# Value sums on quarter columns, means copied by two engines, and an earlier last part of h in a fused attention and mixture-of-experts kernel

### Which function is being tuned?

```python
k_sum = k.reshape(B, H, nb, block, D).max(axis=3)        # B 2, H 8, S 768, D 64, block 32, nb 24
v_sum = v.reshape(B, H, nb, block, D).mean(axis=3)
scores_l = scale * (q @ k.T), masked to |i - j| < 16
scores_s = scale * (q @ k_sum.T) + log(block)
a = softmax(concatenate([scores_l, scores_s]))
x = (a @ concatenate([v, v_sum])) as 1536 tokens x 512
h = maximum(maximum(x @ w1, x @ w2), x @ w3)             # 512 -> 768
x = h @ w_out                                            # 768 -> 512
skip = x @ w_skip; e_idx = argmax(x @ w_gate)            # 8 experts
out = x, plus gate * (relu(x @ e_w1[e]) @ e_w2[e]) where skip > 0   # 512 -> 1024 -> 512
```

### What does the change do?

There are four edits in one.

1. `sum_values(j)` is four matmuls instead of one, one for each pair, with 24 columns of weights and 128 moving columns. Pair p writes rows 32p to 32p+23 of bank 1, columns 0 to 127: the four use the four quarters of the array's columns. The selector shrinks to 24 + 20 columns. All of `sum_values(2)` to `sum_values(5)` now stand between `scores(3)` and `turn_probs(1)`.
2. `place_means` is split: ACT copies pairs 0 and 1 (around `turned_probs(1)` and ahead of `exps(3)`), DVE copies pairs 2 and 3 (ahead of `invert(3)`). Each pair has a semaphore of its own, `mean_placed`. `vsum_placed` counts the second batch only, and `load_all_values` waits for `v_nat_summed` instead.
3. The values of steps 1 and 3 write bank 4, those of all other steps bank 3 (`out_of`), so the values of steps 1 to 4 wait for the x_lo of one step earlier than before.
4. In a step with no unit ahead of the softmax (the fourth of a group, for groups 0 to 4), `hidden_hi(gr, 5)` and `hidden_lo(gr, 5)` come first, ahead of `exps(g + 1)` on ACT and of `mask_max(g + 1)` on DVE. In the last group they stay at unit 18.

```diff
@@ -107,7 +107,7 @@
         k_w = place("k_w", [P, KWS, QUAD, KC])
         v_w = place("v_w", [KC, RING, QUAD, P])
-        v_sel = place("v_sel", [P, P + VT * QUAD - QUAD - (P - KC)])
+        v_sel = place("v_sel", [P, NSUM + (VT - 1) * QUAD])
         k_all = [place(f"k_all{i}", [P, KEYS]) for i in range(PPB)]
@@ -218,8 +218,8 @@
         ps_probs_t = bank[2][:].rearrange("p (t n) -> p t n", t=QUAD)
         ps_vsum = bank[2]
-        ps_sums = bank[1][0:KC]
-        ps_out = bank[3][:, 0:GT]
+        ps_sums = [bank[1][32 * p:32 * p + NSUM, 0:P] for p in range(PPB)]
+        ps_outs = [bank[i][:, 0:GT] for i in (3, 4)]
         ps_turn = bank[4][:, 0:2 * P].rearrange("p (k n) -> p k n", k=2)
@@ -252,6 +252,7 @@
+        mean_placed = [sem(f"mean_placed{p}") for p in range(PPB)]
@@ -324,6 +325,10 @@
             return ps_ring[(UNITS * gr + n) % len(ps_ring)]
 
+        def out_of(g):
+
+            return ps_outs[g % 2 if g < PPB else 0]
+
         def third(t):
@@ -354,7 +359,7 @@
             def load_all_values(p):
                 i = p - PPB
-                sp.wait_ge(vsum_placed, PPB)
+                sp.wait_ge(v_nat_summed, 1)
                 at_least(sp, v_halved, i - 1)
@@ -466,12 +471,15 @@
             def sum_values(j):
 
+
                 if j % 2 == 0:
...
                     pe.wait_ge(v_sel_in, 16)
                 first = (VT - 1 - j) * QUAD
-                mm = pe.matmul(ps_sums, v_sel[:, first:first + KC], v_nat[:, j, :], start=j == 0, stop=j == VT - 1)
+                for p in range(PPB):
+                    mm = pe.matmul(ps_sums[p], v_sel[:, first:first + NSUM], v_nat[:, j, p * P:(p + 1) * P],
+                                   start=j == 0, stop=j == VT - 1)
                 if j == VT - 1:
@@ -479,14 +487,14 @@
                 pe.wait_ge(vsum_made, p - PPB + 1)
                 at_least(pe, probs_t_copied, g)
-                at_least(pe, vsum_placed, p)
+                at_least(pe, vsum_placed, p - PPB)
                 pe.transpose(ps_vsum[0:KC, 0:P], vsum_w[:], ident[:]).then_inc(vsum_t_done, 1)
...
                 at_least(pe, probs_t_copied, g)
                 if g in SUM_TURN:
-                    pe.wait_ge(vsum_placed, SUM_TURN[g] + 1)
+                    pe.wait_ge(vsum_placed, SUM_TURN[g] - PPB + 1)
                 for i in range(QUAD):
@@ -494,13 +502,16 @@
 
                 p, c = pair_of(g)
-                pe.wait_ge(vsum_placed, p + 1)
+                if p < PPB:
+                    pe.wait_ge(mean_placed[p], 1)
+                else:
+                    pe.wait_ge(vsum_placed, p - PPB + 1)
                 pe.wait_ge(v_in[g % RING], 16 * (g // RING + 1))
                 pe.wait_ge(probs_t_copied, g + 1)
-                at_least(pe, x_lo_done, g)
+                at_least(pe, x_lo_done, g if g > PPB else g - 1)
                 for i in range(QUAD):
                     for h in range(2):
-                        mm = pe.matmul(ps_out[h * D:(h + 1) * D, i * QT:(i + 1) * QT],
+                        mm = pe.matmul(out_of(g)[h * D:(h + 1) * D, i * QT:(i + 1) * QT],
                                        v_w[:, g % RING, i, h * D:(h + 1) * D],
@@ -610,11 +621,9 @@
             turn_probs(0)
             scores(3)
-            sum_values(2)
-            sum_values(3)
+            for j in range(2, VT):
+                sum_values(j)
             turn_probs(1)
-            sum_values(4)
-            sum_values(5)
             values(0)
@@ -729,7 +738,7 @@
                 if gr >= XS:
                     act.wait_ge(unit_done, UNITS * (gr - XS) + UPS)
-                act.copy(x_hi[:, gr % XS, g % PPB, :], ps_out).then_inc(x_hi_done, 1)
+                act.copy(x_hi[:, gr % XS, g % PPB, :], out_of(g)).then_inc(x_hi_done, 1)
 
@@ -741,9 +750,8 @@
 
                 act.wait_ge(v_nat_summed, 1)
-                act.copy(v_w[KW:KC, p, :, :],
-                         ps_sums[KW:KC, p * P:(p + 1) * P].unsqueeze(1).to_broadcast([NSUM, QUAD, P])
-                         ).then_inc(vsum_placed, 1)
+                act.copy(v_w[KW:KC, p, :, :], ps_sums[p].unsqueeze(1).to_broadcast([NSUM, QUAD, P])
+                         ).then_inc(mean_placed[p], 1)
 
@@ -764,6 +772,8 @@
                 for n in parts[0]:
                     unit(gr, n)
+                if not parts[0]:
+                    hidden_hi(gr, KF - 1)
                 if g + 1 < STEPS:
@@ -787,7 +797,7 @@
                 if n in TURNS and gr > 0:
                     tail(gr - 1, TURNS.index(n))
-                if n == UPS:
+                if n == UPS and gr == GROUPS - 1:
                     hidden_hi(gr, KF - 1)
@@ -808,16 +818,14 @@
             turned_probs(0)
             exps(2)
+            place_means(0)
             turned_probs(1)
+            place_means(1)
             exps(3)
-            place_means(0)
-            place_means(1)
             x_high(0)
             turned_probs(2)
-            place_means(2)
             x_high(1)
             first_weights_high(0)
-            place_means(3)
             turned_probs(3)
@@ -898,6 +906,12 @@
                                  ksum[:, p, :].unsqueeze(1).to_broadcast([P, QUAD, NSUM])).then_inc(k_placed, 1)
 
+            def place_means(p):
+
+                dve.wait_ge(v_nat_summed, 1)
+                dve.tensor_copy(v_w[KW:KC, p, :, :], ps_sums[p].unsqueeze(1).to_broadcast([NSUM, QUAD, P])
+                                ).then_inc(mean_placed[p], 1)
+
             def mask_max(g):
@@ -921,7 +935,7 @@
                 gr = g // PPB
                 dve.wait_ge(x_hi_done, g + 1)
-                dve.tensor_tensor(x_lo[:, gr % XS, g % PPB, :], ps_out,
+                dve.tensor_tensor(x_lo[:, gr % XS, g % PPB, :], out_of(g),
                                   x_hi[:, gr % XS, g % PPB, :].bitcast(F32), ALU.subtract).then_inc(x_lo_done, 1)
@@ -936,6 +950,8 @@
             def step(g):
                 gr, parts = ffn_of(g)
+                if not parts[0]:
+                    hidden_lo(gr, KF - 1)
                 if g + 1 < STEPS:
@@ -1001,6 +1017,8 @@
             place_keys(5)
             invert(2)
+            place_means(2)
+            place_means(3)
             invert(3)
@@ -1337,8 +1355,8 @@
             mask[odd, :, var, :KW] = np.where(near, 0.0, -1.0e9)
     mask[..., KW:] = np.log(BLOCK)
-    v_sel = np.zeros((P, KC + (VT - 1) * QUAD), f)
-    v_sel[np.arange(P), KC - QUAD + np.arange(P) // BLOCK] = 1.0 / BLOCK
+    v_sel = np.zeros((P, NSUM + (VT - 1) * QUAD), f)
+    v_sel[np.arange(P), NSUM - QUAD + np.arange(P) // BLOCK] = 1.0 / BLOCK
     consts = {
```

### What does the profiler show before the change?

How to read it: one execution, slowest core, us unless ns; L and a number is a source line. 1 busy time by engine, 2 the same in 40 slices (tenths; PEclk the granted TensorE clock), 3 DMA queues, 4 the chain that set the end, 5 groups by cost and what they waited for, 6 DMA issues and landing times.

```text
span 520.0 us, 9745 instructions
## 1 busy us (share of the span) xinstructions
PE 466.0 (90%) x3417; PEld 397.7 (76%) x3418; DVE 209.0 (40%) x509; ACT 178.8 (34%) x463; POOL 64.8 (12%) x79
## 2 busy tenths in 40 slices
PE   2889979999999999999999923798999999999984
PEld 1479959997997999799899812576777777778753
DVE  5466743452433234233212177447222222222471
ACT  2666623333343332343221114435222222222360
POOL 0200032220001000000000001011111111111111
PEclk9989989999999999999999965999999999999998
DMA  8993311610301130200020117917311111111000
GB/s 286 314 322 123 100 60 36 192 56 27 108 26 36 45 106 27 97 1 1 12 85 1 41 51 278 379 49 248 127 40 40 40 40 40 40 40 36 22 16 2
DMA packets 20671, 46.71 MB, mean 90 GB/s; under 512 B 3628, under 2 KB 7468, under 8 KB 20640
## 3 DMA queue, kind: packets, MB, share of 16 engines
q1 hardware_dynamic: 18240, 40.04, 23.0%
q0 software_dynamic: 2400, 6.24, 3.6%
HBM read 37.94 MB, written 9.96 MB: 92 GB/s over the span
## 4 chain that ended last, share of the span: by engine, by line
PE 77%; DVE 8%; ACT 5%; issue 5%; DMA 3%; DVEq 1%; SPq 1%; ACTq 0%; POOL 0%; POOLq 0%
PE bank L559 30%; PE pair L689 15%; PE bank L679 12%; PE bank L574 8%; PE bank L503 3%; PE bank L671 2%; PE pair L462 2%; PE bank L601 2%; PE bank L491 1%; DMA e_raw<-experts_dram 1%; ACT probs L723 1%; DMA rows<-x_rows,index_next 1%; DVE e_lo L1042 1%; PE bank L474 1%; DVE w_lo L934 1%
## 5 line engine op out<-in xcount | busy, mean ns | idle before, releaser
L559 PE MATMUL bank<-x_hi,w_hi 128*128 128x256 f32 x432 | 128.0, 296 | 1.1 <-DVE w_lo L934 0.8
L559 PE MATMUL bank<-x_hi,w_lo 128*128 128x256 f32 x432 | 122.8, 284 | 0.0
L559 PE MATMUL bank<-x_lo,w_hi 128*128 128x256 f32 x432 | 122.7, 284 | 0.0
L559 PEld LDWEIGHTS bank<-x_hi,w_hi 128*128 128x128 f32 x432 | 83.2, 193 | 5.2 <-issue 2.2
L559 PEld LDWEIGHTS bank<-x_lo,w_hi 128*128 128x128 f32 x432 | 83.4, 193 | 0.0
L559 PEld LDWEIGHTS bank<-x_hi,w_lo 128*128 128x128 f32 x432 | 83.2, 193 | 0.0
L689 PE MATMUL pair<-e_hi,u_hi 128*128 128x512 f32 x112 | 47.9, 428 | 4.6 <-DVE u_lo L1188 3.5
L1188 DVE TENSOR_TENSOR u_lo<-bank,u_hi 128x512 fp32r<-128x512 f32 x28 | 19.3, 690 | 80.9 <-ACT u_hi L848 80.9
L679 PE MATMUL bank<-e_hi,r_hi 128*128 128x512 f32 x112 | 46.8, 418 | 3.7 <-DVE e_lo L1042 2.1
L1232 POOL TENSOR_TENSOR probs<-probs,rowinv 128x480 f32<-128x480 f32 x24 | 23.7, 987 | 208.6 <-DVE rowinv L919 208.6
L723 ACT ACTIVATE probs<-probs,negmax 128x120 f32<-128x120 f32 x96 | 36.8, 386 | 24.8 <-DVE negmax L912 24.8
(11 more groups left out here) (158 smaller groups left out, 727.9 us busy)
## 6 DMA issues: line engine op xcount, KB each, us to landing
e_raw<-experts_dram SPq DMA_DIRECT2D x24, 512.0 KB, 5.5
w_raw<-ffn_w_dram SPq DMA_DIRECT2D x7, 768.0 KB, 10.7
v_w<-v_dram SPq DMA_DIRECT2D x24, 192.0 KB, 2.6
k_all<-k_all_dram SPq DMA_DIRECT2D x8, 400.0 KB, 4.8
q_t<-q_dram SPq DMA_DIRECT2D x24, 128.0 KB, 3.6
x_rows<-y_rows SPq DMA_DIRECT2D x12, 256.0 KB, 2.6
out_dram<-y_rows SPq DMA_DIRECT2D x12, 256.0 KB, 2.7
v_nat<-v_nat_dram SPq DMA_DIRECT2D x3, 512.0 KB, 7.3
```

Source lines behind the costliest of these rows:

```text
L559: mm = pe.matmul(ring_of(gr, n)[:, 0:GT], w_parts[a][:, f, (w * KD + k) * P:(w * KD + k + 1) * P], x_parts[c][:, gr % XS, k, :], start=i = ...
```

### How long did it take before?

| | us |
|---|---|
| median of 3 runs | 521.23 |
| the profiled execution | 521.78 |
| its span | 520.0 |
| PE busy (share of the span) | 466.0 (90%) |
| DVE busy | 209.0 (40%) |
| ACT busy | 178.8 (34%) |
| POOL busy | 64.8 (12%) |
| first product of the feed-forward (L559) starts at | 30.25 |
| last product of the feed-forward (L574) starts at | 298.66 |

### What did the forecast say?

PE, busy 90% of the span, was the bound, so gains come from its waits or slow stretches. Start 3.8, last part of h 3.3, clock 1.6 and minus 0.5 make 8.2 us: 521.23 to 513.0 us, range 511.0 to 516.8.

### What happened to the run time?

Run time went down by 1.7%.

The changed kernel takes 512.14 us (median of 4, 511.78 to 512.84), the kernel before 520.92 us beside it: 8.8 us less, ratio 0.9833 with a 95% interval of 0.9816 to 0.9850. The forecast was 513.0 us and 8.2 us less. The profiled execution took 511.78 us. First three rows of its page: the span, the busy times, and the granted clock in 40 slices.

The account below looks back on a forecast made before the run.

Parts of the forecast that it names:

- The sums: Value sums on PE: eight overlapping records take 0.32 us fast, 0.54 slow; rival, quarters stream in turn, chance 0.13.
- The start: Before the feed-forward's first product: shorter sums, new order and second bank bring that product 3.8 us earlier.
- a choice between 4.4 and 3.2: Start gain: 4.4 us if the clock rises during the sums, 3.2 if it stays low throughout; 3.8 taken.
- the walk behind the 4.4: Step-by-step working of the start: sums end at 17.35 us, first product starts at 25.85 instead of 30.25.
- I had DVE decide: End of the start: DVE's list, ending in x_lo 3 at 25.8 us, sets the first product at 25.85.
- Means on two engines: Means 2 and 3 on DVE, 0.6 us each, lie under its wait for step 3's exponentials; uncovered, 1.2 us added.
- The last part of h: Sixth part of the down product, groups 0 to 3: converting it first gains 3.3 us, bounds 2.1 and 4.7.
- the new wait of values: Group 0: after the down product, values wait 1.4 us for the copy of turned probabilities, leaving 1.2 us gain.
- The clock: Low-clock stretches: 1.6 us gained near 75 us, 0.5 us lost at the start.
- The dip near 75 us: Slow products after group 0's idle stretch: loss of 1.6 us expected to go; rival that it stays, chance 0.27.
- The term at the first products: Slow clock at the feed-forward's first products: expected to stay and last up to 1 us longer, minus 0.5 us.
- the four terms: Parts of the forecast gain: start 3.8, last part of h 3.3, clock near 75 us 1.6, clock at start minus 0.5.

Follow-up runs that it names:

- e2: Changed kernel with the four matmuls of a sum all on the first quarter of the array's columns, into four banks; 516.21 us, ratio 0.989.
- e9: Changed kernel with turned probabilities copied before the exponentials in a group's fourth step, and a reordered start (means 0 to 2 on DVE); 509.03 us, ratio 0.979.
- e6: Changed kernel with the means of pairs 2 and 3 copied by ACT, none by DVE; 512.60 us, ratio 0.981.
- e1: Changed kernel with the last part of h back at unit 18, behind the exponentials and the mask; 515.11 us, ratio 0.986.
- e8: Kernel before with the quarter columns alone (four small matmuls a sum and the small selector); 518.00 us, ratio 0.996.
- e7: Kernel before with only the last part of h moved ahead of the softmax in groups 0 to 4; 517.82 us, ratio 0.992.

### Why was the prediction right?

**The sums.** Predicted 0.54 us for each at the low clock and 0.32 at the full one, measured 0.50 and 0.27 to 0.32. That small tiles overlap was read from the scores and the values, and e2 shows it for quarter columns. The Trainium skill ("TensorE: Matmul & The Clock Gate", Part 3, The mechanism) says that a weight load goes under a running matmul only when its row group differs. The traces do not bear this out: the four tiles share all rows and follow at 0.067 us a record at the low clock, and even in one quarter a record and its load take 0.226 us together, no more than the big matmul's 0.231 for as many columns.

**The start.** Predicted 3.8 us, measured 3.6 in the profiled executions and 4.1 from the first sum. The 3.8 was a choice between 4.4 and 3.2, and the walk behind the 4.4 ran ahead of the trace: the last sum was to end at 17.35 and did at 18.04. Behind that are the later landing of the keys (0.5 us) and the first turn (0.3), which I took at 0.79 us, a row from while the clock rose; at the low clock it took 1.08. The end of the chain was named by half. I had DVE decide, and its x_lo 3 did end just ahead of the first product (at 26.55); but turn 3 at 23.03 leads to values 3 and the scores of step 5, both at the low clock (1.12 and 1.08 us), and PE was done with them only at that moment too. The load of the queries of step 5 was left out of my walk. As an estimate, if it took as long as in e9, where it was issued at 13.51 and the scores started at 25.75, it landed near 25.6 us in the changed kernel (issued at 13.37), where the scores start at 25.61: it had next to nothing to spare.

**Means on two engines.** Counted as hidden, with 1.2 us at stake. On DVE they are: the inverse behind them starts at 21.53, 1.6 us after they end, when the exponentials are done. What ACT would have made of them is open (e6).

**The last part of h.** Predicted 1.2 us in group 0 and 2.1 in groups 1 to 3; first product to last copy fell by 5.6 us in the first trace, and by 4.0 to 5.1 between kernels with and without this edit (e1 and e8 against changed, before against e7). The term can be read off directly, from the first product of unit 18 to values: 6.97, 4.91, 5.11 and 5.17 us in groups 0 to 3 before, 6.02, 4.29, 4.29 and 4.31 after. That is 0.95 us in group 0 and 2.3 in the others, 3.25 together beside the 3.3 predicted. Group 0 gives less because the new wait of values, where it was forecast, is 1.7 us and not 1.4.

**The clock.** The dip near 75 us went, as forecast, and e1, e7 and e8 tie it to the edit of the last part of h. Unit 19 took 5.93 us before and 4.32 after: 1.6 us, as predicted. The term at the first products had the wrong sign. I put minus 0.5. The clock fell earlier instead, after the waits of PE ahead of turn 3 and values 3 (1.57 and 0.26 us), so that it was low over values 3 and the scores, ahead of a first product that x_lo 3 held up as long anyway, and over 5 first products instead of 16. From the first product to the values of step 4 it is 7.5 us where it was 8.2, so plus 0.7, which is 1.2 us from the forecast. Eleven products fewer at the low clock are worth 1.0; the other 0.3 us went to w_lo of the second piece of weights, for which PE now waits (0.32 us at 32.47).

**The total.** 3.8 + 3.3 + 1.6 - 0.5 = 8.2 was forecast. Term by term the traces have 3.6 + 3.25 + 1.6 + 0.7, and 9.25 in all up to the last copy; the medians have 8.8. The difference between these two is within what the late part differs by from one execution to the next. So three of the four terms held within 0.3 us, and the miss is the fourth, the clock at the start; in the traces it puts the forecast 1.05 us off, and that the medians are only 0.6 us off is the late part's doing, which is luck.

### What carries over to other kernels?

When a product has few columns of weights, put its parts on different column quarters: the four ran at 3.4 times the pace of one quarter here. ACT and DVE also read that one bank at the same time (19.27 to 19.85 us in the changed kernel), though no gain from that is shown. A shorter piece of a chain is worth more when what stands behind it in each engine's list is moved along, and after each gain the next thing on the chain can be a transfer that no view names as late until then (e9). An idle stretch of PE costs twice if the clock falls behind it: the early rounding of the last part was worth 1.6 us on top of the waiting that it took away. And before a distance of 1 us is read as the worth of an edit, the clock of both traces has to be compared: e6 and e8 are the cases here.

### What did the runs show of the hardware?

A DVE copy of 24 x 512 elements out of a bank took 0.694 us, more than a three-operand instruction that reads 128 x 480 there (0.65 us) and more than ACT's 0.57 for the same copy. Per partition the copy has 512 elements and that instruction 480, so the few partitions save nothing. Matmuls of 128 columns by 24 weights in one quarter took 0.226 us a record at the low clock, in four quarters 0.067. The granted clock is recorded as full (1.00) until 30 us in the trace of the kernel before, while the first sums ran at half the pace of the later ones (1.85 against 0.95 us each) and the scores at 1.08 against 0.64 us.
